# Two Strassen-Winograd sums of layer 2 kept in PSUM instead of SBUF

### Which function is being tuned?

```python
def _moe_ref(x, w_in, w_out):          # layer 1
    h = x @ w_in
    g = h * np.cos(h)
    return (g @ w_out).astype(np.float32)

def _moe2_ref(x, w_in, w_out):         # layer 2, the change is here
    h = x @ w_in
    relu6 = np.clip(h + 3.0, 0.0, 6.0)
    g = h * relu6 / 6.0
    return (g @ w_out).astype(np.float32)

def reference(**kwargs):
    ...
    x = _attn_ref(...).reshape(B * S, D)      # rfft, mix, soft threshold, irfft
    x = _moe_ref(x=x, **moe_kwargs)
    return _moe2_ref(x=x, **moe2_kwargs)
```

### What does the change do?

c11 and c12 lose their SBUF tiles. VectorE writes the sums in place over banks 7 and 2, and ramp and gb read them there. The banks are then free later: p5 of step s (bank 2) waits for the second gb of step s - 1 (`b_g >= 4s - 2`) instead of for c12 of that step, and p2 (bank 7) has no wait of its own any more, since the first gb lies before the second. ScalarE's waits in keep_u1 and keep_u2 for c11_done and c12_done stay.

```diff
-        c11, c12, c22 = r.place("c11", ONE, fp32), r.place("c12", ONE, fp32), r.place("c22", ONE, fp32)
+        c22 = r.place("c22", ONE, fp32)
@@ step2
                 if s == 0:
                     pe.wait_ge(a_g, STEPS1 - 1)
                 else:
-                    pe.wait_ge(c12_done, s)
+                    pe.wait_ge(b_g, 4 * s - 2)
                 product(s, 2, S1, T1, True, p5_done)
-                if s >= 1:
-                    pe.wait_ge(c11_done, s)
                 product(s, 7, A12, B21, True, p2_done)
@@ take_ramp (ScalarE) and take_gb (VectorE)
-                h = (c11[:, 0:w], c12[:, 0:w], c22[:, 0:w], bank[:, x_bank(s), 0:w])[i]
+                h = (bank[:, 7, 0:w], bank[:, 2, 0:w], c22[:, 0:w], bank[:, x_bank(s), 0:w])[i]
@@ take_c11
-                dve.tensor_tensor(c11[:, 0:w], bank[:, 7, 0:w], u1[:, 0:w], ALU.add).then_inc(c11_done, 1)
+                dve.tensor_tensor(bank[:, 7, 0:w], bank[:, 7, 0:w], u1[:, 0:w], ALU.add).then_inc(c11_done, 1)
@@ take_c12
-                dve.tensor_tensor(c12[:, 0:w], bank[:, 2, 0:w], u2[:, 0:w], ALU.add).then_inc(c12_done, 1)
+                dve.tensor_tensor(bank[:, 2, 0:w], bank[:, 2, 0:w], u2[:, 0:w], ALU.add).then_inc(c12_done, 1)
```

### What did one profiled run look like?

One profiled execution on the slowest core, in us unless ns is written; L12 is line 12 of the kernel. 1 busy time (PEld: TensorE's weight loads), 2 busy tenths in 40 slices (PEclk: granted clock), 3 DMA queues, 4 the chain that ended last, 5 costly groups with the idle time before them and its releaser, 6 DMA issues.

```text
span 1186.3 us, 15354 instructions
## 1 busy us (share of the span) xinstructions
PE 1170.2 (99%) x5432; PEld 985.0 (83%) x5432; DVE 805.3 (68%) x827; ACT 775.0 (65%) x1100; POOL 762.2 (64%) x505
## 2 busy tenths in 40 slices
PE   8999979999999999999999999999999999999998
PEld 8888779888888888888888877788888888888898
DVE  2777726677777777777777776766666566566554
ACT  2677656666666666665666567767677676676665
POOL 2577656557767777556677559867647658567544
PEclk9999989999999999999999999999999999999999
DMA  9375537000100110011010021020010100100000
GB/s 250 124 199 154 139 96 269 31 19 18 36 19 19 36 35 18 19 37 53 18 36 1 18 72 36 1 72 1 2 71 1 36 36 1 67 1 1 36 1 32
DMA packets 32793, 62.58 MB, mean 53 GB/s; under 512 B 3585, under 2 KB 11393, under 8 KB 32568
## 3 DMA queue, kind: packets, MB, share of 16 engines
q1 hardware_dynamic: 32718, 61.61, 16.8%
HBM read 37.22 MB, written 24.48 MB: 52 GB/s over the span
## 4 chain that ended last, share of the span: by engine, by line
PE 91%; DMA 2%; ACT 2%; DVE 2%; POOL 1%; issue 1%; SPq 0%; ACTq 0%; DVEq 0%; POOLq 0%
PE banks L627 22%; PE banks L644 21%; PE banks L685 20%; PE banks L666 17%; PE banks L534 2%; PE banks L539 2%; PE banks L535 2%; PE banks L592 2%; PE banks L519 1%; PE banks L555 1%; PE banks L554 1%; DMA xb<-in_x 1%; DVE gb L1199 1%; DMA v<-y_spill 1%; ACT ramp L1023 1%
## 5 line engine op out<-in xcount | busy, mean ns | idle before, releaser
L1341 POOL TENSOR_TENSOR gal<-ga,gah 128x1024 fp32r<-128x1024 f32 (+1 forms) x95 | 250.0, 2632 | 174.8 <-ACT gah L899 173.2
L1422 POOL TENSOR_TENSOR gbl<-gb,gbh 128x512 fp32r<-128x512 f32 (+1 forms) x192 | 250.8, 1317 | 160.6 <-ACT gbh L1030 160.5
L1199 DVE SCALAR_TENSOR_TENSOR gb<-ramp,c 128x512 f32<-128x512 f32 (+1 forms) x144 | 152.4, 1084 | 85.9 <-ACT ramp L1023 85.8
L891 ACT ACTIVATE cosine<-phase,half_pi 128x1024 f32<-128x1024 f32 (+1 forms) x96 | 108.8, 1134 | 132.7 <-DVE phase L1154 132.7
L1172 DVE TENSOR_TENSOR ga<-banks,cosine 128x1024 f32<-128x1024 f32 (+1 forms) x96 | 115.4, 1202 | 113.4 <-ACT cosine L891 113.4
L1030 ACT ACTIVATE gbh<-gb 128x512 fp32r<-128x512 f32 (+1 forms) x192 | 118.4, 622 | 94.0 <-DVE gb L1199 93.1
L1154 DVE TENSOR_SCALAR phase<-phase 128x1024 int32<-128x1024 int32 (+1 forms) x96 | 152.9, 1592 | 3.3
L685 PE MATMUL banks<-gbh,w_lo 128*128 128x512 f32 (+1 forms) x384 | 148.0, 385 | 0.0
L685 PE MATMUL banks<-gbl,w2h 128*128 128x512 f32 (+1 forms) x384 | 147.9, 385 | 0.0
L685 PE MATMUL banks<-gbh,w2h 128*128 128x512 f32 (+1 forms) x384 | 147.9, 385 | 0.0
L666 PE MATMUL banks<-th,w2h 128*128 128x512 f32 (+1 forms) x336 | 130.4, 388 | 2.4 <-DVE c L1190 2.0
(11 more groups left out here) (104 smaller groups left out, 2192.5 us busy)
## 6 DMA issues: line engine op xcount, KB each, us to landing
w<-in_w_ff SPq DMA_DIRECT2D x32, 256.0 KB, 4.9
xb<-in_x SPq DMA_DIRECT2D x32, 192.0 KB, 6.1
y_spill<-y SPq DMA_DIRECT2D x24, 256.0 KB, 2.0
x<-x_spill SPq DMA_DIRECT2D x11, 512.0 KB, 4.0
x_spill<-x SPq DMA_DIRECT2D x11, 512.0 KB, 3.0
x_spill<-xs SPq DMA_DIRECT2D x11, 470.0 KB, 3.7
t<-x_spill SPq DMA_DIRECT2D x10, 512.0 KB, 4.5
out_y<-yt SPq DMA_DIRECT2D x10, 512.0 KB, 3.1
```

What stands on the lines that cost most here:

```text
L1199: dve.scalar_tensor_tensor(out=gb[n % G_BUFS][:, 0:w], in0=ramp[n % G_BUFS][:, 0:w], scalar=6.0, in1=h, op0=ALU.min, op1=ALU.mult).then_in ...
L1341: pool.tensor_tensor(gal[G % 2][:, :, 0:w], ga[G % 2][:, :, 0:w], gah[G % 2][:, :, 0:w].bitcast(fp32), ALU.subtract).then_inc(a_gl, 1)
L1422: pool.tensor_tensor(gbl[n % RING][:, 0:w], gb[n % G_BUFS][:, 0:w], gbh[n % RING][:, 0:w].bitcast(fp32), ALU.subtract).then_inc(b_gl, 1)
```

### How long did it take before?

| | before |
|---|---|
| median of 3 runs | 1187.95 us (1187.48 to 1188.91) |
| the profiled execution's own time | 1188.39 us |
| span of the profile | 1186.3 us |
| PE busy | 1170.2 us (99%) |
| VectorE (DVE) busy | 805.3 us (68%) |
| ScalarE (ACT) busy | 775.0 us (65%) |
| GpSimd (POOL) busy | 762.2 us (64%) |
| granted TensorE clock | 0.995 |

### What did the forecast say?

The prediction took TensorE to bound the kernel in layer 2. Of at most 3.8 us (3.5 + 0.3) to be won in the first duo it kept two thirds, 2.5 us: 1187.95 - 2.5 = 1185.4 us, range 1183.8 to 1187.8.

### Did it help?

The edit hardly moved the run time (-0.43%).

| | before | after |
|---|---|---|
| median of 5 runs | 1187.48 us | 1182.45 us (1182.20 to 1183.26) |
| ratio, 95% interval | | 0.9957 (0.9946 to 0.9968) |
| span of the profile | 1186.3 us | 1181.2 us |
| DVE busy | 805.3 us | 760.9 us |
| POOL busy | 762.2 us | 748.8 us |

The kernel is 0.43% faster, 5.0 us. VectorE's busy time fell by 44.4 us (5.5%) at the same 827 instructions, so nine tenths of what VectorE gave back lay off the path.

What follows compares the result with a forecast made beforehand.

Steps and rivals of the forecast that it cites:

- What bounds the stretch, and where the gain can lie: Layer 2: TensorE bounds the kernel, idle only 2.3 us, all in the first duo (steps 0 to 7); later duos win nothing.
- The mechanism: First duo: gb with c takes 1319 ns, with the bank 688 ns, so c22 comes about 0.6 us sooner.
- The ceiling of 3.8 us: First duo: five steps take 54.49 us instead of 51.0, the next 10.54 instead of 10.20; at most 3.8 us won.
- The discount of a third for GpSimd's own load: First duo: GpSimd's own load keeps a third of the 3.8 us, leaving 2.5 us.
- The way to the other side: TensorE's second product waits until gb has read c12; 0.1 us in each of 47 steps gives about 1192 us; slower 0.07.
- The two sums priced alike: First duo: two of four gb per step, for c11 and c12, should each give back about 0.6 us.

### Why the prediction fell short: the mechanism held, two terms of the sum were mis-sized

The main cause of the measured 5.0 us: in steps 0 to 7 of layer 2, where the helper engines also prepare weights, VectorE's gb with both inputs in SBUF was held up by GpSimd's subtractions and so was late for the sums that TensorE waits for. With c11 and c12 read from their banks gb fell from 1319 to 687 ns there, and TensorE's waits in layer 2 went from 2.3 us to none. With the change in these eight steps alone the kernel took 1182.22 us, in the 40 others alone 1187.39 us (the kernel before beside them: 1187.73 and 1187.64 us).

The prediction said 1185.4 us with a range from 1183.8 us; the time was 1182.45 us, below the range. It forecast the right direction and half of the gain: 2.5 us, measured 5.0 us. Of the 2.95 us between the two times, 0.5 us is its starting point: it began at 1187.95 us, the median of three runs, and the median of all five is 1187.48 us.

- **What bounds the stretch, and where the gain can lie: right.** It said that TensorE loses time only in the first duo. In the later duos steps recur every 10.20 us before and after.
- **The mechanism: right.** It said that gb of c11 and c12 shrinks from 1319 to 688 ns and that c22 comes sooner. It put down part of that difference to contention with GpSimd, and the runs show contention: the same min-multiply, put into the kernel after where GpSimd works, took 677 ns with a bank as one input and 1154 ns with both inputs in SBUF. The size of 0.6 us per gb was a mean that hid what the pauses hang on. In the kernel before, TensorE's four waits for c22 lie in steps 0, 3, 4 and 5 (start us, us, engine, in brackets the wait):

```profile
701.63 0.50 PE L666 MATMUL banks<-th,w2h 128*128 128x512 f32 x1 [0.56 <-DVE c L1190]
731.79 0.50 PE L666 MATMUL banks<-th,w2h 128*128 128x512 f32 x1 [0.20 <-DVE c L1190]
743.21 0.50 PE L666 MATMUL banks<-th,w2h 128*128 128x512 f32 x1 [0.33 <-DVE c L1190]
754.83 0.50 PE L666 MATMUL banks<-th,w2h 128*128 128x512 f32 x1 [0.88 <-DVE c L1190]
```

  The step's first gb, which stands ahead of c22 on VectorE, took 2.38, 1.56, 1.50 and 1.56 us in these steps. In steps 1, 2 and 6, without such a wait, the same instruction with both inputs in SBUF took 0.69, 0.79 and 0.79 us; step 7's took 1.43 us and cost no wait. So SBUF as such doesn't make it long. In step 1, with GpSimd idle from 707.74 to 709.11:

```profile
707.67 0.69 DVE L1199 SCALAR_TENSOR_TENSOR gb<-ramp,c 128x512 f32<-128x512 f32 x1 [1.47 <-ACT ramp L1023]
```

- **The ceiling of 3.8 us: wrong, by 1.1 us. This is the first step that failed.** It was counted from a mark at 709.15 us on the chain of waits, which lies in step 1, and so left step 0 out, although its table of waits counted the pause there (0.56 us at 701.63). The timeline before, step 0 (start us, us, engine):

```profile
697.43 2.40 POOL L1341 TENSOR_TENSOR gal<-ga,gah 128x1024 fp32r<-128x1024 f32 x1 [4.17 <-ACT gah L899]
698.00 2.38 DVE L1199 SCALAR_TENSOR_TENSOR gb<-ramp,c 128x512 f32<-128x512 f32 x1 [1.74 <-ACT ramp L1023]
...
700.90 0.68 DVE L1190 TENSOR_TENSOR c<-banks,u 128x512 f32<-128x512 f32 x1
```

and after:

```profile
697.35 2.41 POOL L1339 TENSOR_TENSOR gal<-ga,gah 128x1024 fp32r<-128x1024 f32 x1 [4.17 <-ACT gah L897]
697.88 0.69 DVE L1197 SCALAR_TENSOR_TENSOR gb<-ramp,banks 128x512 f32<-128x512 f32 x1 [1.70 <-ACT ramp L1021]
...
699.09 0.68 DVE L1188 TENSOR_TENSOR c<-banks,u 128x512 f32<-128x512 f32 x1
```

  Before, gb was listed until 700.38, 0.55 us after GpSimd's layer-1 subtraction had ended at 699.83; beside the same subtraction it now takes 0.69 us, and c22 starts 1.81 us sooner. With the change in step 0 alone that step was 1.10 us shorter in the trace (the time, 1186.25 us, is 1.0 us shorter and fits, but its ratio's interval, 0.9983 to 1.0001, reaches 1).
- **The discount of a third for GpSimd's own load: wrong, by 1.3 us. This is the second.** It rested on no row of a wait by TensorE for GpSimd; there was none. With the change in steps 1 to 7 alone the kernel took 1183.33 us, ratio 0.9967 (0.9954 to 0.9980), and the stretch from the start of step 1 to that of step 8 was 3.85 us shorter: the whole ceiling. GpSimd's load was there as the thing that held VectorE up, and that fell away with the banks. The sum as it should have stood is 3.8 + 1.1 = 4.9 us; the traces differ by another 0.1 us ahead of layer 2.
- **The way to the other side, that TensorE's later wait, for a gb instead of for c12, costs 0.1 us per step: empty.** With the waits changed alone the kernel took 1187.71 us, ratio 1.0000 (0.9991 to 1.0009).
- **The two sums priced alike, 0.6 us for each one's gb:** they weren't alike. With c11 alone in its bank the kernel took 1183.33 us (4.4 us gained), with c12 alone 1186.31 us (1.4 us). The gb of c11 stands ahead of c12 and c22 in VectorE's order, the gb of c12 behind them.

The Trainium skill (SBUF — State Buffer, section Who interferes with whom) says that a VectorE instruction with two SBUF inputs contends with a GpSimd instruction that reads SBUF, and that one with at most one SBUF input, outside the modes that use two ports, does not. The trace agrees: 1154 ns against 677 ns, and 2.38 us against 0.69 us in step 0.

What stays open: why sixteen unheld VectorE operations of 0.69 us, put back into these eight steps, cost 3.2 us (1185.60 us) and not the whole 5.0 us; and how much of the 3.3 us gained by halving GpSimd's gbl (1184.03 us) came through shorter turns on VectorE and how much through gb's buffers coming free sooner.

### What carries over to other kernels?

A VectorE instruction that is long in some steps and short in others, at one shape, should be laid beside GpSimd's timeline: the time it is held is listed as its duration, not as a wait. Where one of its inputs comes out of PSUM anyway and the bank can stay taken for one or two operations more, adding in place and reading the bank there takes it out of GpSimd's way at no instruction's cost. Before sizing such a gain, count TensorE's pauses from the stage's very first step, and take a discount only for a wait that a row shows.

### What did the runs show of the hardware?

- VectorE, 128x512 fp32, beside a GpSimd subtraction: 677 to 681 ns with a bank as an input, 1154 to 1209 ns with two reads of SBUF, also when both are the same tile (1209 ns) and also when the result goes to a bank (1168 ns). One add was listed for 1.15 us, of which 0.55 us lay behind GpSimd's end. Where GpSimd was idle, gb with both inputs in SBUF took 0.69 us.
- A plain copy from SBUF, which has one input only, was held too: 935 ns against 681 ns from a bank. The Trainium skill (SBUF — State Buffer, section Who interferes with whom) counts plain copies among the operations that can use both ports when their operands meet its conditions; the trace agrees.
- Two kernels that differ only in one input of sixteen VectorE operations of the first duo, a bank or SBUF, took 1185.60 and 1190.96 us.
- GpSimd was held as well, in its turn. From 690 to 760 us its gbl hardly changed (1437 ns before, 1418 ns after), but its first short weight operation, which stands beside VectorE's gb, took 913 ns before and 460 ns after (before, then after):

```profile
L1353 POOL TENSOR_TENSOR w<-w 128x128 f32<-128x128 f32 x3 | 2.7, 913 | 0.0
```

```profile
L1351 POOL TENSOR_TENSOR w<-w 128x128 f32<-128x128 f32 x3 | 1.4, 460 | 0.0
```

- A TensorE pause costs more than its listed wait: in step 0 of the kernel before the wait was 0.56 us, the first matmul behind it was listed for 0.50 us instead of 0.39 us, and the step took 1.10 us longer (11.77 us) than in the kernel with the change in step 0 alone (10.67 us), which has no pause there.
